# Attention with two MLP layers in float32: reciprocals that ride in unused columns, keys used as loaded, and weights split on GpSimd

### Which function is being tuned?

```python
def attention(q, k, v):                      # (4, 8, 576, 64)
    scores = (1 / sqrt(64)) * (q @ k.transpose(0, 1, 3, 2))
    scores = where(block_i >= block_j, scores, -1e9)
    attn = exp(scores - max(scores))
    attn = attn / (sum(attn) + 1e-9)
    return attn @ v

def moe(x):                                  # (4, 576, 512)
    x_prev = x shifted by one position
    xk = mu_k * x + (1 - mu_k) * x_prev
    xr = mu_r * x + (1 - mu_r) * x_prev
    k = maximum(xk @ w_k, 0)
    return sigmoid(xr @ w_r) * (k * k @ w_v)

def moe2(x):
    u = x + (maximum(x.T @ w_tok1, 0) @ w_tok2).T
    return u + maximum(u @ w_ch1, 0) @ w_ch2
```

### Which lines change?

The reciprocals are written into columns of chunk 8's probabilities that held zeros, so that the turn of group 7 turns them too, and they go to DRAM from the turned probabilities; their own matmul and copy are gone. Keys are used as they are loaded, and queries alone are scaled, by 1/8. GpSimd makes both the high and the low parts of the weights. The first MoE tile is mixed in eight parts, one in each of the last eight steps. There is one `SPREAD` instead of two; the transfer queue has a new order; `keep_front` and `keep_back` stand behind chunks 5 and 7 instead of 3 and 6; the warm-up has 13 matmuls instead of 24; and the products and scaling of the last pair run beside the first MoE tile.

```diff
-WARM = 24
+WARM = 13
...
+        INVERSES = PR[:, POFF[8] + width(8):POFF[8] + width(8) + NB]
...
# sync: issue order
+            def keys(it, s):
                 pair = it * 2 + s
+                if later(it):
+                    sp.wait_ge(s_ready, pair * 9 - 9)
                 sp.dma_start(KR[:, s, :, :], kT[pair]).then_inc(k_in[s], 16)
...
+            def queries(it, s):
+                pair = it * 2 + s
+                if later(it - 1):
+                    sp.wait_ge(q_kept, pair - 3)
+                elif later(it):
+                    sp.wait_ge(first_q, 2 + s)
                 sp.dma_start(QR[:, s, :, :], qT[pair]).then_inc(q_in[s], 16)
...
             def inverses_out(it, s):
                 pair = it * 2 + s
-                sp.wait_ge(rinv_kept, pair + 1)
-                sp.wait_ge(x_back_done, pair - 1 + XB_FREE)
+                if later(it) or s:
+                    sp.wait_ge(x_back_done, pair + XB_FREE)
+                sp.wait_ge(pt_ready, turn_count(it, s, 7) + 1 + PT_FREE)
                 sp.dma_start(inverse[s].rearrange("h (j q) -> j h q", q=BLOCK),
-                             TURNED[0:NB, :].rearrange("p (h q) -> p h q", h=2)).then_inc(inverse_out, 16)
+                             PT[DH:DH + NB, 26 * P:27 * P].rearrange("p (h q) -> p h q", h=2)).then_inc(inverse_out, 16)
...
-            next_keys_queries(1, 0)
-            with sp.Fori(1, PAIRS // 2 - 1) as it:
-                next_keys_queries(it, 1)
-                inverses_out(it - 1, 0)
-                values(it - 1, 1)
-                inverses_in(it - 1, 0)
-                next_keys_queries(it + 1, 0)
-                inverses_out(it - 1, 1)
-                values(it, 0)
-                inverses_in(it - 1, 1)
-                weights(it)
...
+            for n in range(PAIRS):
+                if n + 3 < PAIRS:
+                    keys(*divmod(n + 3, 2))
+                inverses_out(*divmod(n, 2))
+                if n + 4 < PAIRS:
+                    queries(*divmod(n + 4, 2))
+                inverses_in(*divmod(n, 2))
+                if n + 2 < PAIRS:
+                    values(*divmod(n + 2, 2))
+                if n % 2 and n < PAIRS - 4 or n == PAIRS - 4:
+                    weights((n + 2) // 2)
...
# tensor
+                if g == 7:
+                    pe.wait_ge(rinv_done, it * 2 + s + 1)
...
-                nc.tensor.matmul(PS[0:NB, 6 if more else 3, 3 * P:4 * P], RINV[:, s, 0:NB], IDF[:, :], start=True, stop=True).then_inc(rinv_turned, 1)
...
# vector
-                nc.vector.reciprocal(RINV[:, s, 0:9], SUMG[:, s, 0:9]).then_inc(rinv_done, 1)
+                dve.wait_ge(t_ready, 8 * n - 8 + T_FREE)
+                nc.vector.reciprocal(INVERSES, SUMG[:, s, 0:9]).then_inc(rinv_done, 1)
...
-            def step(it, s, before, more, casts):
...
+            def step(it, s, before, more, chunk):
+                for j in range(NB):
+                    if more:
+                        maximum(*ahead(it, s, 1), j)
                     if j == 3:
                         inverse_sums(it, s)
+                    if j == 5 and before:
+                        keep_front(*before)
+                    if j == 7 and before:
+                        keep_back(*before)
+                if chunk is not None:
+                    mix(0, [chunk])
...
             for j in range(NB):
                 maximum(0, 0, j)
+                if j == 2:
+                    dve.wait_ge(q_in[1], 16)
+                    nc.vector.tensor_scalar(QS[:, 1, :, :], QR[:, 1, :, :], DH ** -0.5, None, ALU.mult).then_inc(first_q, 1)
...
+            squares(0)
+            keep_front(PAIRS // 2 - 1, 1)
+            keep_back(PAIRS // 2 - 1, 1)
...
# gpsimd
-                nc.gpsimd.tensor_tensor(KS[:, s, :, :], KR[:, s, :, :], by, ALU.mult).then_inc(key_kept, 1)
...
+            def weights(it):
+                pool.wait_ge(wb_in, it * 32 + 32)
+                parts = ((WKR_RAW, WKR_HI, WKR_LO, NKR // 8), (WV_RAW, WV_HI, WV_LO, NV // 8))
+                for raw, hi, lo, n in parts:
+                    ws = bass.ds(it * n, n)
+                    nc.gpsimd.tensor_tensor(hi[:, ws], raw[:, ws], SCALES[:, 1:2].to_broadcast([P, n]), ALU.mult).then_inc(wb_hi, 1)
```

More of the change, by code:

```diff
@@ L124, in program @@
         PT = at("PT", TOK + 12800, [28 * P])
[L125 to L132, removed]
+        SPREAD = at("SPREAD", TOK + 27136, [S])
+        INVERSES = PR[:, POFF[8] + width(8):POFF[8] + width(8) + NB]
+        KR = at("KR", P3, [2, 2, S])
+        QR = at("QR", P3 + 9216, [2, NB + 1, BLOCK])
+        QS = at("QS", P3 + 14336, [2, NB + 1, BLOCK])
+        VB = at("VB", P3 + 19456, [2, NCH, P])
         o = R + 143360
@@ L137, in program @@
         SUMG = at("SUMG", o + 1024, [2, 10])
-        RINV = at("RINV", o + 1120, [2, 10])
-        TURNED = at("TURNED", o + 1536, [P])
         MU = at("MU", o + 2048, [2, CD])
@@ L143, in program @@
         SUM = at("SUM", o + 2176, [2, 10])
-        HALVES = at("HALVES", o + 2272, [2])
+        SCALES = at("SCALES", o + 2272, [2])
         assert o + 2304 <= 212800
@@ L155, in program @@
         zeros_done, nmax_zero = sem("zeros_done"), sem("nmax_zero")
-        first_q, first_key = sem("first_q"), sem("first_key")
-        q_kept, key_kept = sem("q_kept"), sem("key_kept")
+        first_q, first_key, q_kept = sem("first_q"), sem("first_key"), sem("q_kept")
         s_ready, max_done, exp_done = sem("s_ready"), sem("max_done"), sem("exp_done")
         guard_done, rinv_done = sem("guard_done"), sem("rinv_done")
-        rinv_turned, rinv_kept = sem("rinv_turned"), sem("rinv_kept")
         inverse_out = sem("inverse_out")
-        spread_in = [sem(f"spread_in{s}") for s in range(2)]
+        spread_in = sem("spread_in")
         t_ready, pt_ready, pv_done = sem("t_ready"), sem("pt_ready"), sem("pv_done")
@@ L230, in _ @@
         def _(sp):
-            def keys_queries(it, s):
+            def keys(it, s):
                 pair = it * 2 + s
+                if later(it):
+                    sp.wait_ge(s_ready, pair * 9 - 9)
                 sp.dma_start(KR[:, s, :, :], kT[pair]).then_inc(k_in[s], 16)
-                sp.dma_start(QR[:, s, :, :], qT[pair]).then_inc(q_in[s], 16)
[L237 to L246, removed]
+            def queries(it, s):
[4 more added lines that the diff above has]
+                    sp.wait_ge(first_q, 2 + s)
+                sp.dma_start(QR[:, s, :, :], qT[pair]).then_inc(q_in[s], 16)
             def values(it, s):
                 pair = it * 2 + s
-                sp.wait_ge(pv_done, pair * 2 - 2 + PV_FREE)
+                if later(it):
+                    sp.wait_ge(pv_done, pair * 2 - 2 + PV_FREE)
                 sp.dma_start(VB[:, s, 0:4, :], v[pair, 0:4 * P, :].rearrange("(j p) d -> p j d", p=P)).then_inc(v_in[s], 16)
@@ L266, in inverses_in @@
                 for h in range(2):
-                    sp.dma_start(SPREAD[s][DH * h:DH * h + DH, :],
-                                 inverse[s, h:h + 1, :].to_broadcast([DH, S])).then_inc(spread_in[s], 16)
+                    sp.dma_start(SPREAD[DH * h:DH * h + DH, :],
+                                 inverse[s, h:h + 1, :].to_broadcast([DH, S])).then_inc(spread_in, 16)
             def weights(it):
@@ L278, in _ @@
             sp.dma_start(KR[:, 0, :, 0:4 * BLOCK], kT[0][:, :, 0:4 * BLOCK]).then_inc(first_key, 16)
-            sp.dma_start(QR[:, 0, :, :], qT[0]).then_inc(q_in[0], 16)
+            queries(0, 0)
             sp.dma_start(KR[:, 0, :, 4 * BLOCK:S], kT[0][:, :, 4 * BLOCK:S]).then_inc(k_in[0], 16)
-            keys_queries(0, 1)
+            queries(0, 1)
+            keys(0, 1)
             sp.dma_start(IDF[:, :], const).then_inc(const_in, 16)
+            values(0, 0)
+            queries(1, 0)
+            keys(1, 0)
+            values(0, 1)
+            queries(1, 1)
             sp.dma_start(MU[:, 0, :], mu_k.rearrange("(c p) -> p c", p=P), allow_slow_non_contiguous=True).then_inc(mu_in, 16)
             sp.dma_start(MU[:, 1, :], mu_r.rearrange("(c p) -> p c", p=P), allow_slow_non_contiguous=True).then_inc(mu_in, 16)
-            values(0, 0)
             weights(0)
-            next_keys_queries(1, 0)
-            with sp.Fori(1, PAIRS // 2 - 1) as it:
-                next_keys_queries(it, 1)
-                inverses_out(it - 1, 0)
-                values(it - 1, 1)
-                inverses_in(it - 1, 0)
-                next_keys_queries(it + 1, 0)
-                inverses_out(it - 1, 1)
-                values(it, 0)
-                inverses_in(it - 1, 1)
-                weights(it)
[L298 to L310, removed]
+            for n in range(PAIRS):
[9 more added lines that the diff above has]
+                    weights((n + 2) // 2)
             sp.wait_ge(tok_zero, 2)
@@ L356, in scores @@
                 pair = it * 2 + s
-                first = not later(it) and s == 0
-                keys = KR if first else KS
-                if j == 0 and first:
```

(131 more changed lines are left out.)

### What does the profiler show before the change?

The page is one execution under the profiler, slowest core; times in us unless marked ns, Lnnn a source line. Parts: engine busy times, 40 slices in busy tenths (PEclk is TensorE's granted clock), DMA queues, the critical chain, the costliest instruction groups (busy, mean ns, idle before and its releaser), DMA issues.

```text
span 801.0 us, 14227 instructions
## 1 busy us (share of the span) xinstructions
PE 787.1 (98%) x5056; PEld 690.0 (86%) x5056; DVE 342.7 (43%) x657; ACT 261.0 (33%) x660; POOL 223.1 (28%) x170
## 2 busy tenths in 40 slices
PE   8999999989999999999999999999999999999998
PEld 5555555559898989898989989999999999999998
DVE  4666666865554545454571542212312123121211
ACT  6778877763232232323114212201102011020110
POOL 3444444544444444434357900000000000000000
PEclk9999999999999999999999999999999999999999
DMA  7555555312000000000044000000000000000001
GB/s 250 177 183 182 185 185 185 94 48 88 2 0 0 0 0 0 0 0 0 0 157 158 1 0 0 1 1 39 0 15 25 0 39 0 23 17 0 40 0 39
DMA packets 26220, 42.68 MB, mean 53 GB/s; under 512 B 3664, under 2 KB 15184, under 8 KB 26192
## 3 DMA queue, kind: packets, MB, share of 16 engines
q1 hardware_dynamic: 26192, 42.29, 16.0%
HBM read 37.49 MB, written 4.79 MB: 53 GB/s over the span
## 4 chain that ended last, share of the span: by engine, by line
PE 91%; DVE 5%; issue 2%; ACT 2%; DVEq 0%; POOL 0%; ACTq 0%
PE PS L350 74%; PE PS L392 5%; PE PS L375 5%; PE PS L432 3%; DVE XSL L757 1%; PE PS L532 1%; PE PS L418 1%; DVE NMAX L588 1%; ACT PT L861 1%; PE PS L455 1%; PE PS L405 1%; ACT PR L838 1%; DVE XSH L755 1%; DVE XU L642 0%; DVE RB L670 0%
## 5 line engine op out<-in xcount | busy, mean ns | idle before, releaser
L956 ACT ACTIVATE HH<-PS 128x384 fp32r<-128x384 f32 x72 | 35.4, 492 | 239.1 <-PE PS L350 239.1
L350 PE MATMUL PS<-UH,C_HI 128*128 128x384 f32 x288 | 96.2, 334 | 0.0
L350 PE MATMUL PS<-UL,C_HI 128*128 128x384 f32 x288 | 96.2, 334 | 0.0
L350 PE MATMUL PS<-UH,C_LO 128*128 128x384 f32 x288 | 96.2, 334 | 0.0
L350 PE MATMUL PS<-HH,C_LO 128*128 128x384 f32 x288 | 96.2, 334 | 0.0
L350 PE MATMUL PS<-HH,C_HI 128*128 128x384 f32 x288 | 96.2, 334 | 0.0
L350 PE MATMUL PS<-HL,C_HI 128*128 128x384 f32 x288 | 96.2, 334 | 0.0
L804 DVE SCALAR_TENSOR_TENSOR HL<-PS,HH 128x384 fp32r<-128x384 f32 x72 | 40.2, 558 | 120.1 <-ACT HH L956 120.1
L838 ACT ACTIVATE PR<-PS,NMAX 128x64 f32<-128x64 f32 (+2 forms) x144 | 75.3, 530 | 31.3 <-DVE NMAX L588 26.5
L588 DVE TENSOR_REDUCE NMAX<-PS 128x1 f32<-128x64 f32 (+2 forms) x144 | 64.4, 484 | 45.9 <-PE PS L375 45.8
L962 POOL TENSOR_TENSOR XL<-RB,XH 128x384 fp32r<-128x384 f32 x48 | 51.8, 1097 | 68.4 <-ACT XH L875 68.4
(11 more groups left out here) (101 smaller groups left out, 1538.2 us busy)
## 6 DMA issues: line engine op xcount, KB each, us to landing
KR<-in_kT SPq DMA_DIRECT2D x15, 576.0 KB, 5.8
C_RAW<-in_w_c SPq DMA_DIRECT2D x2, 3072.0 KB, 10.5
QR<-in_qT SPq DMA_DIRECT2D x16, 320.0 KB, 6.0
SPREAD<-inverse SPq DMA_DIRECT2D x32, 144.0 KB, 3.1
VB<-in_v SPq DMA_DIRECT2D x16, 256.0 KB, 2.7
out<-XU SPq DMA_DIRECT2D x5, 768.0 KB, 3.3
WKR_RAW<-in_w_kr SPq DMA_DIRECT2D x8, 384.0 KB, 3.7
WV_RAW<-in_w_v SPq DMA_DIRECT2D x8, 256.0 KB, 4.1
```

What stands on the lines that cost most here:

```text
L350: last = nc.tensor.matmul(o, a, b, start=start and i == 0, stop=stop and i == n - 1)
L956: nc.scalar.activation(HH[:, f, :], PS[:, f % 3, 0:TILE], ACT.Relu).then_inc(h_hi, 1)
```

### How fast was the old version?

| | |
|---|---|
| time, median of 3 runs | 802.96 us (802.54 to 803.02) |
| the profiled execution, time and span | 802.75 us and 801.0 us |
| TensorE busy | 787.1 us (98%) |
| VectorE busy | 342.7 us (43%) |
| ScalarE busy | 261.0 us (33%) |
| GpSimd busy | 223.1 us (28%) |
| granted TensorE clock | 1.0 |
| first MoE matmul | at 176.23 us |

### What did the forecast say?

The prediction took attention, up to 176 us, to be bound by TensorE, VectorE and ScalarE waiting in a ring. From 803.0 us, 11 us of gains and 5.5 us of loss gave about 797.5 us, 789 to 807 in 8 of 10 cases.

### What happened to the run time?

New time over old: 0.993, so faster.

The changed kernel takes 797.09 us (median of five runs, 795.43 to 800.1) against 802.96 us before (802.4 to 803.38): a ratio of 0.993, with a 95% interval of 0.9915 to 0.9946. The prediction was 797.5 us.

A forecast was written before the change was run, and what follows sets the result against it.

The forecast's parts named there:

- handover: From attention to the first MoE tile: TensorE's 1.80 us wait goes and mixing leaves the last two pairs, 4 us gained.
- 13 or 14 pairs, without the wait for reciprocals: In the attention pairs: removing the 0.39 us matmul that turns the reciprocals gains 0.2 us a pair, 3 us in all.
- later return of the reciprocals: In the pairs: reciprocals queue behind the next keys and return after VectorE's chunk 6 maximum is due, 5.5 us lost.
- start and first pairs: At the kernel's start: 2 us gained by the shorter warm-up, another 2 us by weight casts leaving VectorE in the first pairs.
- the 0.4 us a pair: In the pairs: half the shortfall of the late reciprocals, taken over 14 pairs as 5.5 us lost.
- the casts' 2 us: In the first pairs: the weight casts leave VectorE, 2 us gained.
- The strongest way to slower: In the pairs: keys delay the small transfer in full, 1.2 us a pair, 17 us lost against 11 gained, about 809 us.

### Why was the prediction right, and where its terms were not?

The main cause of the measured 5.9 us is the handover from attention to the first MoE tile. Mixing that tile over eight pairs instead of the last two is worth 4.1 us: with nothing but the mixing put back into the last two pairs, in a changed kernel that does not wait for the reciprocals, the time rises from 794.38 to 798.47 us. The pairs themselves became 3.7 us shorter, and most of that was given back by the reciprocals, which came back late from their way through DRAM.

The terms, as predicted and as measured:

| term | predicted | measured |
|---|---|---|
| handover | -4 | -4.1 |
| 13 or 14 pairs, without the wait for reciprocals | -3 | -3.7 |
| later return of the reciprocals | +5.5 | +2.7 |
| start and first pairs | -4 | about 0 |
| sum | -5.5 | -5.1, and -5.9 between the medians |

The terms of the pairs and of the start are read from profiled executions, the other two from medians. The kernel before, measured again beside these runs, differed by up to 0.9 us, so 0.8 us between the last two numbers is within what the terms can tell.

- **The handover: the size was right, and the cause, but not what the wait was for.** The prediction said that TensorE stood 1.80 us for the first mixed tile and that mixing stretched the last two pairs. The stretch from the front product of pair 13 (its first product of probabilities and values) to the first MoE matmul went from 24.25 to 20.15 us. The data was not what TensorE stood for, though. The four parts that the first matmul needs were ready at 168.41 us, nearly 8 us before it started at 176.23 us; it was held by VectorE's leave to write the PSUM banks, which stands in VectorE's program behind the mixing of all eight parts. Whether giving that leave earlier would have done without the spread mixing was not run.
- **The late reciprocals: the mechanism was right, the size was half.** The prediction said that they stand behind the next keys in the queue and reach VectorE after the maximum of chunk 6 is due. With a constant in their place, and no wait, the time fell by 2.7 us to 794.38 us. With their two transfers moved ahead of the keys and the queries, and everything else kept, it fell to 794.77 us, and the 13 pairs took 128.68 us in both. The term that was mis-sized is the 0.4 us a pair: it is 2.7/13, or 0.2 us. The keys land in 4.2 us and not in the 5.8 us of the kernel before, and a pair is only held up when the return slips past a limit: undisturbed pairs took 9.88 us, disturbed ones up to 10.97 us. The Trainium skill ("DMA: Bandwidth & Descriptors", section "Queues, rings and completion order") says that each DMA engine consumes the descriptors of a ring in order. The traces agree: in one pair of each kernel, 2.41 us pass between issuing the write of the reciprocals and issuing their read-back when they stand behind the keys, and 1.23 us when they stand ahead. They do not tell this order from a mere sharing of the engines with the keys.
- **The pairs: the size was near, the reason wrong.** The prediction counted 0.2 us a pair for the removed matmul of 0.39 us. That matmul put back alone cost 0.55 us in the whole kernel; TensorE's later wait for ScalarE took up 0.25 us of each 0.39 us, shrinking from 1.06 to 0.81 us. With the matmul, VectorE's copy of its result, the earlier places of the scaling and the weight casts all put back, the time was 796.84 us, and the 13 pairs took 130.74 us instead of 128.68 us, where the kernel before took 132.39 us. So 2.06 of the 3.71 us belong to this work, most of it VectorE's; its pieces were not told apart, and the cause of the other 1.65 us stays open.
- **The start: this step failed.** The prediction took 2 us from the shorter warm-up and 2 us more from the weight casts that leave the first pairs. The first front product started at 19.59 us before, and after the change between 18.25 and 21.13 us in six traces with the new start, 19.20 us in the mean. With the old warm-up of 24 matmuls put back, and no wait for the reciprocals, the time was 794.42 us against 794.38 us, although the first scores began 1.8 us later; the first front product came at 19.15 us against 19.11 us. The prediction had named what must land first, keys and queries, and took 2 us all the same: in the trace of the changed kernel VectorE stood 2.21 us for the second pair's queries, and TensorE behind it 2.12 us. Putting VectorE's scaling of the second pair's queries later changed nothing either (794.16 us). Of the casts' 2 us, the first pair shows 0.6 us (10.60 us before, 9.96 us after), which the 3.7 us of the pairs hold already; with the casts put back among the old work, that pair took 10.02 us, so not even these 0.6 us are shown to be theirs.

Two errors thus met: 4 us too much gained at the start, and 2.8 us too much lost to the queue. That the predicted time was good to 0.4 us is partly luck: they nearly cancel.

The strongest way to slower, a full slip of every pair by 1.2 us, did not happen, but the slowest run shows its beginning: in the profiled execution of the changed kernel the 13 pairs took 132.30 us, 3.6 us more than without the wait.

### What carries over to other kernels?

A small transfer on whose return a pipeline waits belongs ahead of the bulk loads in its queue: here the same round trip cost about 3 us behind the keys and nothing measurable ahead of them. Work that is needed only at a seam is best cut into pieces that fit into earlier idle time, even if the total is the same. Before a wait is put down to data, look at which count ended it: a leave to write a buffer, raised late in another engine's program, holds an engine up just as long. An instruction on the busiest engine is worth removing only if no wait stands behind it that swallows the time: look at the next wait on that engine before counting its length.

### What did the runs show of the hardware?

TensorE's speed in the first 14 us differed between traces of the same start. The changed kernel, in four windows of 1 us (length, TensorE's busy time and count, granted clock, DMA share, GB/s):

```profile
10.00:11.00 1.00, 0.61 (x2) 0.67 0.11 34
11.00:12.00 1.00, 1.00 (x8) 0.50 0.06 20
12.00:13.00 1.00, 1.00 (x10) 0.50 0.00 0
13.00:14.00 1.00, 1.00 (x7) 0.63 0.00 0
```

and the scores in the same stretch (busy time, mean ns of one, idle before):

```profile
L364 PE MATMUL PS<-KR,QS 64*64 64x512 f32 x4 | 2.0, 1084 | 2.1 <-ACT PR L799 2.1
```

After 2.12 us without a matmul the clock fell to 0.50, that is 1.2 GHz, for more than two microseconds, and 64x512 matmuls took 1084 ns instead of the 614 ns of the kernel before. The Trainium skill ("TensorE: Matmul & The Clock Gate", "Part 1: The HAM clock gate") gives an idle TensorE half the clock and says that the count of slow matmuls at a kernel's start varies from run to run. The trace agrees with the half by its 0.50. What had not been expected is that with the second pair's queries scaled later the matmuls were as slow (1057 ns) while the recorded clock of those windows was 1.00: early in a run the duration of a matmul tells more than that record.

The time was also less steady with the late reciprocals: five runs of the changed kernel spread over 4.7 us, and four runs of the kernel with the reciprocals first in the queue over 1.0 us. The reciprocals are not all of it: against the trace without the wait, the slowest run lost 3.6 us in the pairs and 2.0 us in the start, where the second pair's queries landed late.
